# Chunked attention and two FFNs: normalization moved to ScalarE for twelve units, fewer fillers, the gate's operand and the order of loads changed

### Which function is being tuned?

```python
# q, k, v: (4, 8, 768, 64); mem_k, mem_v: (4, 8, 8, 64)
for c in range(24):                              # chunk of 32 tokens
    k_full = concat([mem_k, k[:, :, max(0, 32*c - 16):min(768, 32*c + 40)]])
    v_full = concat([mem_v, v[:, :, same window]])
    scores = matmul(q_c, k_full.T) / sqrt(64)
    a = exp(scores - max(scores)); a = a / (sum(a) + 1e-9)
    out[:, :, c] = matmul(a, v_full)
x = out.transpose(0, 2, 1, 3).reshape(3072, 512)
h = x @ w_in1                                    # 512 x 2048
x = (s * relu(h)**2 + b) @ w_out1                # 2048 x 512
h = x @ w_in2
return (h * sigmoid(1.702 * h)) @ w_out2
```

### What does the change do?

- The loads of the second block's q and k, and of the scalars s and b, are issued by ScalarE at its start, and no longer by SyncE. The later loads of weights, q, k and v stand in another order.
- Ahead of the first transposes TensorE runs one filler product and no longer six; one more stands behind the first scores.
- ScalarE makes the high parts of the first two weight blocks ahead of the FFN, and no longer of the first three; for w_in, GpSimd casts the third.
- The gate of the first FFN multiplies the hidden value in PSUM by relu, and no longer relu by relu, so the first product waits for the gate where it had waited for relu.
- For units 16 to 27, ScalarE multiplies the probabilities by the inverted sum in two instructions, one for each head, in the second half of the beat; VectorE had done it in one instruction, right behind the reciprocal.

```diff
 # SyncE's loads
             load_qk(0, slice(H // 2, H), qk_loaded[0])
-            for column, scalar in ((s_col, s), (b_col, b)):
-                sp.dma_start(column[:, :], ...).then_inc(sb_loaded, 16)
-            load_qk(1, slice(0, H), qk_loaded[1])
             load_v(0, s_v[0], s_v_loaded[0])
...
             load_v(2, s_v[0], s_v_loaded[0])
+            load_w_in(0, 1)
             load_steady_qk(4)
-            load_w_in(0, 1)
...
             load_steady_v(4)
+            load_steady_qk(5)
             load_w_out(0, 2)
-            load_steady_qk(5)
             load_w_in(0, 3)
             load_w_out(0, 3)
-            load_steady_v(5)
...
-                            if kind == 1 and n % HP == 1 and there(HP * j):
+                            if kind == 2 and n % HP == 2 and there(HP * j):
                                 load_steady_v(j)
 # GpSimd (CAST = 2, EARLY = 3)
-                    if f >= EARLY:
+                    if f >= CAST:
                         pool.wait_ge(w_in_loaded[w_slot(part, f)], 16 * w_turn(part, f))
                         nc.gpsimd.tensor_copy(hi, raw).then_inc(w_hi_first_in, 1)
...
             first_normalize(5)
+            first_normalize(6)
             split_w_in(0, 1)
-            first_normalize(6)
+            first_normalize(7)
             split_w_out(0, 1)
-            first_normalize(7)
+            split_v(FIRST // HP)
             split_w_in(0, 2)
-            split_v(FIRST // HP)
-            split_w_out(0, 2)
...
-                    if mm == 0 and EARLY <= f + 1 < NF:
-                        split_w_out(0, f + 1)
+                    if mm == 0 and f + CAST < NF:
+                        split_w_out(0, f + CAST)
 # TensorE
-                    pe.wait_ge(gated_done if part_of(mm) else nonlin_done, step - 1)
+                    pe.wait_ge(gated_done, step - 1)
...
-            keep_busy(s_bank_p, 6, 4)
+            keep_busy(s_bank_p, 1, 4)
...
                     first_score(r)
+                if r == 0:
+                    keep_busy(s_bank_p, 1, 4)
 # ScalarE
+            act.dma_start(heads(q_raw[:, 1, :]), q[0, :, QT:2 * QT, :]...).then_inc(qk_loaded[1], 16)
+            act.dma_start(heads(k_raw[NMEM:P, 1, :]), k[0, :, second, :]...).then_inc(qk_loaded[1], 16)
+            act.dma_start(heads(k_raw[0:NMEM, 1, :]), mem_k[0]...).then_inc(qk_loaded[1], 16)
+            for column, scalar in ((s_col, s), (b_col, b)):
+                act.dma_start(column[:, :], ...).then_inc(sb_loaded, 16)
...
+            def normalize(n):
+                act.wait_ge(inv_ready, nth(n))
+                for h in range(2):
+                    last = nc.scalar.activation(probs[:, n % 2, h, :], probs[:, n % 2, h, :], ACT.Copy,
+                                                scale=inv_total[:, n % 2, h:h + 1])
+                last.then_inc(probs_ready, 1)
...
                     if there(n):
                         copy_x_hi(n)
+                    if there(n + 2) and not pool_normalizes(n + 2):
+                        normalize(n + 2)
...
-                if r in (3, 5, 8):
-                    first_split_w_in_hi((r - 3) // 2)
-                if r in (4, 6, 9):
-                    split_w_out_hi(0, (r - 4) // 2)
+                if r in (3, 6):
+                    first_split_w_in_hi(r // 3 - 1)
+                if r in (4, 8):
+                    split_w_out_hi(0, r // 4 - 1)
...
-                            if mm == 0 and EARLY <= f + 1 < NF:
-                                split_w_out_hi(0, f + 1)
+                            if mm == 0 and f + CAST < NF:
+                                split_w_out_hi(0, f + CAST)
 # VectorE
                 nc.vector.reciprocal(inv_total[:, n % 2, :], total_e[:, :]).then_inc(inv_ready, 1)
-                if not pool_normalizes(n):
-                    dve.wait_ge(inv_ready, nth(n))
-                    nc.vector.tensor_tensor(probs[:, n % 2, :, :], probs[:, n % 2, :, :],
-                                            inv_total[:, n % 2, :].unsqueeze(2).to_broadcast([QT, 2, P]), ALU.mult
-                                            ).then_inc(probs_ready, 1)
...
-                    nc.vector.scalar_tensor_tensor(out=gated[:, 0:n], in0=nonlin[:, 0:n], scalar=s_col[:, 0:1],
+                    nc.vector.scalar_tensor_tensor(out=gated[:, 0:n], in0=hid[f % 2][:, 0:n], scalar=s_col[:, 0:1],
                                                    in1=nonlin[:, 0:n], op0=ALU.mult, op1=ALU.mult
                                                    ).then_inc(gated_done, 1)
```

More of the change, by code:

```diff
@@ L20 @@
 EARLY = 3
+CAST = 2
 PRE = 2
@@ L372, in _ @@
             load_qk(0, slice(H // 2, H), qk_loaded[0])
-            for column, scalar in ((s_col, s), (b_col, b)):
-                sp.dma_start(column[:, :], scalar.rearrange("(o n) -> o n", o=1).to_broadcast([P, 1])
-                             ).then_inc(sb_loaded, 16)
-            load_qk(1, slice(0, H), qk_loaded[1])
             load_v(0, s_v[0], s_v_loaded[0])
@@ L706, in _, with heads @@
         def _(act):
+            def heads(buffer):
+                return buffer.rearrange("p (h d) -> p h d", h=H)
+            second = slice(QT - LEFT, QT - LEFT + WIN)
+            act.dma_start(heads(q_raw[:, 1, :]), q[0, :, QT:2 * QT, :].rearrange("h s d -> s h d")
+                          ).then_inc(qk_loaded[1], 16)
+            act.dma_start(heads(k_raw[NMEM:P, 1, :]), k[0, :, second, :].rearrange("h s d -> s h d")
+                          ).then_inc(qk_loaded[1], 16)
+            act.dma_start(heads(k_raw[0:NMEM, 1, :]), mem_k[0].rearrange("h s d -> s h d")).then_inc(qk_loaded[1], 16)
+            for column, scalar in ((s_col, s), (b_col, b)):
+                act.dma_start(column[:, :], scalar.rearrange("(o n) -> o n", o=1).to_broadcast([P, 1])
+                              ).then_inc(sb_loaded, 16)
             act.wait_ge(ident_ready, 1)
```

### What does the profiler show before the change?

How to read it: one execution, slowest core, us unless ns; L and a number is a source line. 1 busy time by engine, 2 the same in 40 slices (tenths; PEclk the granted TensorE clock), 3 DMA queues, 4 the chain that set the end, 5 groups by cost and what they waited for, 6 DMA issues and landing times.

```text
span 1243.9 us, 20902 instructions
## 1 busy us (share of the span) xinstructions
PE 1227.5 (99%) x7132; PEld 1137.1 (91%) x7132; DVE 641.8 (52%) x2052; ACT 579.8 (47%) x1830; POOL 245.3 (20%) x247
## 2 busy tenths in 40 slices
PE   8899999999999999999999999999999999999998
PEld 5799999999999999988888899999999999999997
DVE  5778777776666677766445433323232333233322
ACT  5666666665666676766444522223222222222222
POOL 3764223323232322222035400000000000000000
PEclk9999999999999999999999999999999999999999
DMA  7643112121121122120133300101000000000000
GB/s 142 157 109 90 50 33 67 40 67 33 40 58 39 33 65 47 33 65 10 47 108 108 111 20 7 39 13 39 14 32 20 32 20 32 13 33 13 23 3 26
DMA packets 126093, 60.06 MB, mean 48 GB/s; under 512 B 94247, under 2 KB 118823, under 8 KB 125991
## 3 DMA queue, kind: packets, MB, share of 16 engines
q1 hardware_dynamic: 125991, 58.74, 18.1%
HBM read 46.14 MB, written 12.58 MB: 47 GB/s over the span
## 4 chain that ended last, share of the span: by engine, by line
PE 94%; DVE 3%; ACT 2%; issue 1%; DMA 0%; POOL 0%; DVEq 0%; POOLq 0%
PE psum L648 42%; PE psum L667 21%; PE psum L669 21%; PE psum L590 3%; PE psum L614 3%; PE psum L601 2%; PE psum L578 1%; PE psum L512 1%; PE psum L577 1%; DVE qk_lo L938 1%; ACT qk_hi L732 0%; DVE total_e L954 0%; DVE ffn L1003 0%; DVE attn L961 0%; DMA result<-in_moe_w_in_dram 0%
## 5 line engine op out<-in xcount | busy, mean ns | idle before, releaser
L648 PE MATMUL psum<-x_hi,win_hi 128*128 128x384 f32 (+2 forms) x1024 | 352.6, 344 | 0.0
L648 PE MATMUL psum<-x_lo,win_hi 128*128 128x384 f32 (+2 forms) x1024 | 347.0, 339 | 0.0
L648 PE MATMUL psum<-x_hi,win_lo 128*128 128x384 f32 (+2 forms) x1024 | 345.5, 337 | 0.0
L648 PEld LDWEIGHTS psum<-x_hi,win_hi 128*128 128x128 f32 x1024 | 193.2, 189 | 8.4
L648 PEld LDWEIGHTS psum<-x_lo,win_hi 128*128 128x128 f32 x1024 | 193.0, 188 | 8.3
L648 PEld LDWEIGHTS psum<-x_hi,win_lo 128*128 128x128 f32 x1024 | 192.7, 188 | 3.6
L669 PE MATMUL psum<-g_hi,wout_lo 128*128 128x384 f32 (+2 forms) x512 | 174.4, 341 | 0.0
L669 PE MATMUL psum<-g_lo,wout_hi 128*128 128x384 f32 (+2 forms) x512 | 174.3, 340 | 0.0
L669 PE MATMUL psum<-g_hi,wout_hi 128*128 128x384 f32 (+2 forms) x512 | 172.9, 338 | 0.0
L788 ACT ACTIVATE g_hi<-ffn 128x384 fp32r<-128x384 f32 x128 | 67.2, 525 | 197.5 <-PE psum L667 196.3
L469 POOL TENSOR_TENSOR attn<-attn,inv_total 96x256 f32<-96x256 f32 x100 | 84.5, 845 | 353.6 <-DVE inv_total L958 348.5
(11 more groups left out here) (105 smaller groups left out, 1846.1 us busy)
## 6 DMA issues: line engine op xcount, KB each, us to landing
attn<-in_k_dram SPq DMA_DIRECT2D x31, 240.0 KB
attn<-in_v_dram SPq DMA_DIRECT2D x30, 240.0 KB
attn<-x_scratch SPq DMA_DIRECT2D x32, 192.0 KB, 2.3
attn<-in_q_dram SPq DMA_DIRECT2D x31, 192.0 KB
out_dram<-result SPq DMA_DIRECT2D x7, 768.0 KB, 3.5
result<-in_moe_w_in_dram SPq DMA_DIRECT2D x16, 256.0 KB, 3.2
result<-in_moe_w_out_dram SPq DMA_DIRECT2D x16, 256.0 KB, 2.7
attn<-in_moe_w_in_dram SPq DMA_DIRECT2D x16, 256.0 KB, 2.7
```

The costliest lines, as they stand in the source:

```text
L648: last = nc.tensor.matmul(dst, w[:, f, kt, :], x[:, mm % 2, kt, 0:n], start=(kt + i == 0), stop=(kt == KT - 1 and i == 2))
```

### How fast was the old version?

| | |
|---|---|
| time, median of 3 runs | 1245.25 us (1244.37 to 1245.64) |
| the profiled execution | 1245.83 us, span 1243.9 us |
| TensorE busy | 1227.5 us, 99% of the span |
| VectorE busy | 641.8 us, 52% |
| ScalarE busy | 579.8 us, 47% |
| GpSimd busy | 245.3 us, 20% |
| mean granted TensorE clock | 0.996 |
| chain that ended last | TensorE 94%, VectorE 3%, ScalarE 2%, issue 1% |

### Did it help?

Run time went down by 0.5%.

| | before | changed |
|---|---|---|
| time, median | 1244.81 us (6 runs, 1243.84 to 1246.81) | 1238.55 us (6 runs, 1237.23 to 1241.36) |
| ratio, 95% interval | 1 | 0.995 (0.9939 to 0.9962) |
| profiled execution, its span | 1245.83 us, 1243.9 us | 1238.25 us, 1236.4 us |
| VectorE busy | 641.8 us | 609.7 us |
| ScalarE busy | 579.8 us | 587.8 us |

A forecast was written before the change was run, and what follows sets the result against it. The prediction took TensorE, busy for 99% of the span, to bound the kernel, with VectorE leading in the first 130 us. It summed 1245.2 - 3 (start) - 4 (first FFN tile) = 1238.2 us, range 1233 to 1243.5 us.

The forecast's parts named there:

- VectorE bounds the first tile, and moving the normalization helps though ScalarE takes the work on: First FFN tile: VectorE loses twelve multiplications of 743 ns, ScalarE gets twice 390 ns in their place.
- 4 us from the first tile: First FFN tile: 4 us gained from TensorE's waits for VectorE's normalization and the clock's loss, not all 7.5 us.
- a little shorter: Gate of the first FFN: reading PSUM, its 842 ns may get a little shorter.
- 3 us from the start: Start: with one filler ahead, the transposes can start at about 6 us, 3 us less.
- The added filler falls into a wait for the softmax: Start: the filler added behind the first scores falls into a wait for the softmax; no size given.
- The wait of the first product for the gate is free: First FFN: the first product's additional wait for the gate is a whole product old and should be free.
- The rival of 1248 us: Clock falls without fillers, ScalarE awaits reciprocals: waits grow some 5 us, giving 1248 us; slower by over 0.2%: chance 0.06.

### Why was the prediction right in sum, and which of its terms were off?

**Main cause.** In the first FFN tile VectorE was the engine that ran late, in part because GpSimd's subtractions for the weights held it up. It was busy for 16.3 of the 20 us from 60 to 80 us, ScalarE waited 14.1 us in all for its gate and TensorE 5.7 us for its normalization; behind the longest of these waits TensorE's granted clock fell, to 0.50 from 64 to 66 us, which cost another 1.7 us. Two parts of the change relieve it, and either of them is enough for the first tile (16 steps; measured from step 0 to step 14, 75.2 us before): with the normalization alone moved to ScalarE the kernel took 1241.8 us and with the gate alone reading PSUM 1241.0 us, 3.7 and 4.1 us below the kernel before; in the traces the way through the first tile became 5.9 and 5.4 us shorter, and neither had the fall of the clock at 64 us. With all parts it was 5.3 us. With the normalization alone put back the changed kernel took 2.7 us more and with the gate alone put back 1.2 us more, the latter within the noise: the other part stayed.

**VectorE bounds the first tile, and moving the normalization helps though ScalarE takes the work on: right.** ScalarE paid 2 x 395 ns for each unit of attention, nearly the 2 x 390 ns that had been read off its exponentials, and from 60 to 80 us it was busy for 16.4 us and not 11.4 us. TensorE's waits for the normalization fell from 5.7 to 2.5 us; the longest had been 2.4 us, and with it went the low clock behind it.

**4 us from the first tile: too low.** The traces show 5.3 us of the 7.5 us that the waits and the clock's loss had been put at: 3.2 us fewer waits for the normalization, 1.7 us of clock, and a small rest. The gate had been given next to nothing ("a little shorter") and fell from 842 to 617 ns. The mean of 842 ns was not the gate's own work: the same instruction took 0.61 us alone and up to 1.75 us beside GpSimd's subtraction for the weights, and VectorE's multiplication for the normalization took 0.42 us alone and 1.31 us beside one. With one operand in PSUM the gate took about 0.62 us at most in the first 140 us. The step that failed is that the mean durations were read as the work. By 0.61 and 0.42 us for the work, 7.6 of the 22.4 us of the 16 gates and 12 multiplications, about a third, were spent being held up.

**3 us from the start: too high.** The first FFN step's relu came 2.2 us earlier, but putting the start back (the loads by SyncE, six fillers ahead) cost only 1.2 us, in the traces and in the medians. The other 1.0 us is put down, without a run that shows it, to a fall of the granted clock from 40 to 44 us, worth some 1.7 us, which is in the trace of the kernel before, in neither of the other two, and in no term of the prediction. The prediction had the first pair of transposes begin at about 6 us, once the 448 KB were in. The first of them did begin at 6.02 us, but the second waited for the other half of the heads until 8.1 us, though its last load was issued at 3.0 us in both kernels. ScalarE's 448 KB and the first v now came through the queues at the same time: these moved 195 GB/s from 4 to 6 us, where they had moved 40. This is the chain of waits of the changed kernel in its first 13 us (start, us, what):

```profile
3.02 5.09 DMA attn<-in_mem_k_dram
8.11 0.04 issue
8.16 0.42 PE psum L522
...
9.17 1.15 PE psum L535 x10
10.32 2.01 PE psum L508 x2
12.32 0.69 PE psum L535 x6
```

**The added filler falls into a wait for the softmax: wrong, since it outlasts the wait.** Its two matmuls took 2.0 us, on the chain, where three of the same shape took 1.45 us in the kernel before, from 7.7 us on. The masked maxima for which the second scores wait were ready at 11.24 us, but TensorE was held by the filler until 12.3 us, so it held TensorE for about 1 us more than the wait. That is read from the trace; no run took the filler alone away.

**The wait of the first product for the gate is free: right.** No wait of TensorE for the gate appears, from the start to the end of the trace.

**The order of loads and casts** was given no term. With the old order put back the kernel took 1237.2 us, so the new one is no source of the gain. In the traces the first tile was 1.4 us shorter with the old order, and TensorE's waits for the normalization 1.0 us instead of 2.5 us.

The sum, 7 us predicted and 6.3 us measured, came out this close by luck, because one term was too high and the other too low.

**The rival of 1248 us**, in which the clock falls in more stretches without the fillers, ScalarE stands still for VectorE's reciprocals and the waits grow by 5 us, did not come: the waits for the normalization fell, and the granted clock was 1.00 from 0 to 128 us (its matmuls were slow up to 14 us even so, as told below). In a small way its mechanism is there. ScalarE waited 3.0 us for reciprocals, once for 1.5 us, and TensorE's wait of 1.8 us, the larger part of the 2.5 us that were left, hangs on that one (timeline of the changed kernel; L974 adds a constant to the sums, L978 is the reciprocal):

```profile
46.45 1.27 POOL L439 TENSOR_TENSOR win_lo<-result,win_hi 128x512 fp32r<-128x512 f32 x1
46.49 1.25 DVE L974 TENSOR_SCALAR total_e<-total 96x2 f32<-96x2 f32 x1
...
47.77 0.16 DVE L978 RECIPROCAL inv_total<-total_e 96x2 f32<-96x2 f32 x1
...
47.97 0.69 ACT L763 ACTIVATE attn<-attn,inv_total 96x128 f32<-96x128 f32 x2 [1.50 <-DVE inv_total L978]
...
48.72 0.38 PE L597 MATMUL psum<-ident,attn 96*128 96x96 f32 x2 [1.83 <-ACT attn L763]
```

The addition works on two elements per partition and takes 0.15 us in most places; here it ended with GpSimd's subtraction. With the old order of loads and casts it took 0.45 us at this point, and TensorE's wait was 0.7 us.

### What carries over to other kernels?

Two remedies for the same late engine do not add up; try each alone before paying for both. Read the minimum of an instruction's duration beside its mean: where the mean is far above it, look at what the neighbour engine runs at that moment, and an operand in another memory can be worth as much as moving the work. This holds for small instructions too: an addition on two elements per partition grew from 0.15 to 1.25 us. A filler put into a wait must be shorter than the wait at the clock that TensorE has at that point.

### What did the runs show of the hardware?

The VectorE instructions here with two operands in SBUF were held up by GpSimd's subtractions, which read SBUF, beside them. The 16 gates of 128x384 have the same shape; read from SBUF, they took 842, 945 and 1083 ns on average in three kernels and up to 1.75 us, and with one operand in PSUM 614 to 617 ns in five kernels. The addition with one operand in SBUF (TENSOR_SCALAR, 96x2) was held up as well, 1.25 us and not 0.15 us. The Trainium skill, SBUF — State Buffer, section "Who interferes with whom", states that a VectorE instruction with two SBUF inputs contends with a GpSimd instruction that reads SBUF, and that one with at most one does not unless it runs in a 2-port perf mode, a mode that it says `tensor_scalar` can enter. The traces agree for the gate and the multiplication; for the addition they show the hold-up but not the mode.

After the start TensorE's matmuls took as long as at the lower of its two levels (1.2 and 2.4 GHz), while the granted clock stood at 1.00 in the profile. In the changed kernel a transpose of q at 6 us took this (timeline):

```profile
6.02 0.42 PE L522 MATMUL psum<-ident,attn 96*128 96x96 f32 x1 [2.42 <-DMA attn<-in_mem_k_dram]
```

In the kernel before, behind 7.6 us of fillers, the same transpose took this, and further on, where the granted clock had fallen, 0.42 us again:

```profile
8.94 0.25 PE L526 MATMUL psum<-ident,attn 96*128 96x96 f32 x1
...
13.48 0.42 PE L526 MATMUL psum<-ident,attn 96*128 96x96 f32 x1
```

So the 1.00 of the changed kernel's first 14 us is not to be read as the higher level. The six fillers did not keep that level either: in the kernel before the granted clock was 0.50 from 14 to 16 us. In the execution with only the normalization moved it was 0.50 from 12 to 22 us, and step 0 came 2.5 us later than in the kernel before, with the same start in both programs. So where the first stage stands by a single trace is uncertain by about 2 us, and its parts are better compared by medians. The Trainium skill, TensorE: Matmul & The Clock Gate, section "What's actually happening", says that the half rate is the default state and that activity lifts it; the first fillers agree: in both kernels the first ones took about 1.1 us each, where three of the same shape took 1.45 us in the kernel before, from 7.7 us on.
